# Linear attention and two MLPs on one core: GpSimd's multiplication by the inverted denominators moved four pairs back, with four wide buffers and an unrolled SyncE program

## The diff under test

GpSimd normalises pair u-4 in pair u instead of u-2, from four wide buffers instead of two; VectorE normalises the last four pairs in chunks 2 to 5 of the first MLP block, where it did the last two in chunks 3 and 4. The four buffers lie over the tile `yrow` and the tile `yt`, which are now one and are used later. SyncE's loops over the pairs are written out with constants, and in each pair the spread load (`rec_in`) is issued ahead of the weight pieces' load and of the wait for VectorE's maximum or split, not behind them.

```diff
--- before.py
+++ after.py
@@ -37,7 +37,7 @@
 PT = 2 * MT + 1
 LOW, HIGH = TAIL + 2 * P, 2 * P
 QUARTER = S // 4
-REP, ZW = 32, 2 * DH + 64
+REP, ZW, WIDE = 32, 2 * DH + 64, 4
 GROUPS = [(8, 1), (0, 4), (4, 4)]
 TILES = N // P
 BT = 3
@@ -134,8 +134,9 @@
         w1_sb = [whole[:, 4 * a * UW:(4 * a + 2) * UW].rearrange("p (l c f) -> p l c f", l=2, c=DC) for a in range(2)]
         w2_sb = [whole[:, (4 * a + 2) * UW:(4 * a + 4) * UW].rearrange("p (l c d) -> p l c d", l=2, c=EFC) for a in range(2)]
 
-        yrow_words = sb("yrow", [P, BT, XW // 2])
-        yrow = yrow_words[:].bitcast(F16)
+        y_words = sb("y_words", [P, DC * BN + BT * XW // 2])
+        yrow_words = y_words[:, DC * BN:].rearrange("p (r d) -> p r d", r=BT)
+        yrow = yrow_words.bitcast(F16)
 
         stage = sb("stage", [P, 2, 2, Q])
         stage_all = stage[:].rearrange("p a w n -> p (a w n)")
@@ -158,12 +159,12 @@
         slot_at, slot_gap, slot_count = (table(MAINS) for _ in range(3))
         og_token = table(2).bitcast(I32)
 
-        rec_wide = yrow_words[:].rearrange("p r d -> p (r d)")[:, 0:2 * S].rearrange("p (a n) -> p a n", a=2)
+        rec_wide = y_words[:, 0:WIDE * S]
+        yt = y_words[:, 0:DC * BN].bitcast(F16).rearrange("p (l c n) -> p l c n", l=2, c=DC)
         relu3 = sb("relu3", [P, GB, BN])
         zrow = relu3[:].rearrange("p a n -> p (a n)")[:, 0:XW // 2]
         g_sb = (whole[:, 6 * UW + 4 * DM * BT:6 * UW + 4 * DM * BT + GB * BN].rearrange("p (a n) -> p a n", a=GB),
                 stage_all.bitcast(F16)[:, 6 * DM:6 * DM + GB * BN].rearrange("p (a n) -> p a n", a=GB))
-        yt = sb("yt", [P, 2, DC, BN], F16)
         w_mx = sb("w_mx", [P, 2, 8])
         v_mx = sb("v_mx", [P, PAIRS])
         s_red = sb("s_red", [P, 4])
@@ -395,76 +396,56 @@
                 sp.dma_start(wg_raw[:, :, c * E:(c + 1) * E],
                              (w_gate, w_ogate)[c].rearrange("(c p) e -> p c e", p=P)).then_inc(mlp_loaded, 16)
 
-            def held(x):
-                return x if isinstance(x, int) else sp.snap(x)
-
-            def rec_out(i, k, a):
-                u, made = held(i * 2 + k), held(i * 2 + (k + 1))
-                sp.wait_ge(rec_made, made)
-                sp.dma_start(recs[bass.ds(u, 1), :].rearrange("o (p t) -> (o p) t", t=PT), rec[:, a, :]).then_inc(rec_stored, 16)
-
-            def den_over(i, a):
-                copied = held(i * 2 + (a + 1))
-                sp.wait_ge(low_copied, copied)
-                sp.wait_ge(high_copied, copied)
-                sp.dma_start(rec[:, a, :], den_sb[0:P:REP, a, :].rearrange("g (i t) -> g i t", t=PT)).then_inc(den_moved, 16)
-
-            def rec_in(i, k, a):
-                u, stored_by = held(i * 2 + k), held(i * 32 + (k * 16 + 16))
-                sp.wait_ge(rec_stored, stored_by)
-                if isinstance(u, int) and u == PAIRS - 1:
-                    sp.wait_ge(x_ready, PAIRS - 2)
+            def wide(u):
+                return rec_wide[:, u % WIDE * S:u % WIDE * S + S]
+
+            def rec_out(u):
+                sp.wait_ge(rec_made, u + 1)
+                sp.dma_start(recs[u].rearrange("(p t) -> p t", t=PT), rec[:, u % 2, :]).then_inc(rec_stored, 16)
+
+            def den_over(u):
+                sp.wait_ge(low_copied, u + 1)
+                sp.wait_ge(high_copied, u + 1)
+                sp.dma_start(rec[:, u % 2, :], den_sb[0:P:REP, u % 2, :].rearrange("g (i t) -> g i t", t=PT)).then_inc(den_moved, 16)
+
+            def rec_in(u):
+                sp.wait_ge(rec_stored, u * 16 + 16)
+                if u > 1:
+                    sp.wait_ge(rec_loaded[u % 2], u // 2 * 32)
+                if u >= WIDE:
+                    sp.wait_ge(x_ready, u - WIDE + 1)
                 for hh in range(2):
-                    sp.dma_start(rec_wide[DH * hh:DH * hh + DH, a, :],
-                                 recs[bass.ds(u, 1), S * hh:S * hh + S].to_broadcast([DH, S])).then_inc(rec_loaded[a], 16)
-
-            def next_pair(i, a):
-                pair, head = i * 2 + (a + 2), i * 4 + 2 * (a + 2)
-                if not isinstance(i, int):
-                    pair, head = sp.snap(pair), sp.snap(head)
-                sp.wait_ge(projected, i * 12 + 6 * (a + 1))
-                load_qk(pair, a)
-
-                sp.wait_ge(kv_summed, i * 2 + (a + 1))
-                sp.wait_ge(v_searched, i * 2 + (a + 1))
-                load_v(head, a)
-
-            def first_phase(i, a):
-                later = not isinstance(i, int) or i * 2 + a > 0
-                next_pair(i, a)
-                if later:
-                    rec_out(i, a - 1, 1 - a)
-                den_over(i, a)
-                sp.wait_ge(piece_max, i * 2 + (a + 1))
-                if isinstance(i, int) and i == PAIRS // 4 - 1:
-                    load_pieces(0, a, a)
-                else:
-                    load_pieces(i + 1, a, i * 2 + (a + 2))
-                if later:
-                    rec_in(i, a - 1, 1 - a)
-
-            for a in range(2):
-                first_phase(0, a)
-            with sp.Fori(1, PAIRS // 4 - 1) as i:
-                for a in range(2):
-                    first_phase(i, a)
-            for a in range(2):
-                first_phase(PAIRS // 4 - 1, a)
-            sp.wait_ge(consts_made, 2)
-            for e in range(E):
-                sp.dma_start(rows[e * REGION:e * REGION + P, :], zrow).then_inc(pads_stored, 16)
-            with sp.Fori(PAIRS // 4, PAIRS // 2 - 1) as i:
-                for a in range(2):
-                    next_pair(i, a)
-                    rec_out(i, a - 1, 1 - a)
-                    den_over(i, a)
-                    sp.wait_ge(piece_lo, i * 2 + (a + 1 - PAIRS // 2))
-                    load_pieces(i - (PAIRS // 4 - 1), a, i * 2 + (a + 2 - PAIRS // 2))
-                    rec_in(i, a - 1, 1 - a)
-            for a in range(2):
-                rec_out(PAIRS // 2 - 1, a - 1, 1 - a)
-                den_over(PAIRS // 2 - 1, a)
-                rec_in(PAIRS // 2 - 1, a - 1, 1 - a)
+                    sp.dma_start(wide(u)[DH * hh:DH * hh + DH, :],
+                                 recs[u:u + 1, S * hh:S * hh + S].to_broadcast([DH, S])).then_inc(rec_loaded[u % 2], 16)
+
+            def next_pair(u):
+                sp.wait_ge(projected, u * 6 + 6)
+                load_qk(u + 2, u % 2)
+
+                sp.wait_ge(kv_summed, u + 1)
+                sp.wait_ge(v_searched, u + 1)
+                load_v(2 * u + 4, u % 2)
+
+            for u in range(PAIRS):
+                if u + 2 < PAIRS:
+                    next_pair(u)
+                if u > 0:
+                    rec_out(u - 1)
+                den_over(u)
+                if u > 0:
+                    rec_in(u - 1)
+                if u < PAIRS // 2:
+                    sp.wait_ge(piece_max, u + 1)
+                    piece = (u + 2) % (PAIRS // 2)
+                    load_pieces(piece // 2, u % 2, piece)
+                elif u + 2 < PAIRS:
+                    piece = u + 2 - PAIRS // 2
+                    sp.wait_ge(piece_lo, piece - 1)
+                    load_pieces(piece // 2, u % 2, piece)
+                if u == PAIRS // 2 - 1:
+                    sp.wait_ge(consts_made, 2)
+                    for e in range(E):
+                        sp.dma_start(rows[e * REGION:e * REGION + P, :], zrow).then_inc(pads_stored, 16)
 
 
             w1_v = w1.rearrange("e (c p) f -> e p c f", p=P)
@@ -483,8 +464,8 @@
             sp.wait_ge(num_done, PAIRS)
             for m in range(2):
                 load_unit(0, m, m)
-            rec_out(PAIRS // 2 - 1, 1, 1)
-            rec_in(PAIRS // 2 - 1, 1, 1)
+            rec_out(PAIRS - 1)
+            rec_in(PAIRS - 1)
 
             def turn_y(n):
 
@@ -610,28 +591,29 @@
 
             def normalise(u, a):
                 pool.wait_ge(rec_loaded[a], (u - a) * 16 + 32)
-                nc.gpsimd.tensor_tensor(x_of(u, 0, S), x_of(u, 0, S), rec_wide[:, a, :], ALU.mult).then_inc(x_ready, 1)
+                nc.gpsimd.tensor_tensor(x_of(u, 0, S), x_of(u, 0, S), rec_wide[:, bass.ds(u % WIDE * S, S)], ALU.mult).then_inc(x_ready, 1)
 
             def both(u, a, phase):
                 sums_second(u)
                 if phase:
                     piece_hi_of(u, a)
-                if not isinstance(u, int) or u > 1:
-                    normalise(u - 2, a)
+                if not isinstance(u, int) or u >= WIDE:
+                    normalise(u - WIDE, a)
                 sums_first(u + 1)
 
             def last_pair():
                 sums_second(PAIRS - 1)
                 piece_hi_of(PAIRS - 1, 1)
-                normalise(PAIRS - 3, 1)
+                normalise(PAIRS - 1 - WIDE, 1)
                 nc.gpsimd.partition_all_reduce(warm[:], ones[:, 0:1], P, RMAX)
 
             sums_first(0)
             sums_second(0)
             later_constants()
             sums_first(1)
-            both(1, 1, 0)
-            with pool.Fori(1, PAIRS // 4) as i:
+            for u in range(1, WIDE):
```

(14 more changed lines are left out.)

## The computation

```python
def _attn_ref(q, k, v, w_phi):            # 4 batches x 8 heads, 576 tokens, head width 64, w_phi 64 x 128
    def phi(x):
        proj = np.einsum('bhsd,df->bhsf', x, w_phi)
        proj = proj - np.max(np.abs(proj), axis=-1, keepdims=True)
        return np.concatenate([np.exp(proj), np.exp(-proj)], axis=-1)
    q_p, k_p = (phi(q), phi(k))
    kv = np.einsum('bhsf,bhsd->bhfd', k_p, v)
    z = np.sum(k_p, axis=2)
    num = np.einsum('bhsf,bhfd->bhsd', q_p, kv)
    den = np.einsum('bhsf,bhf->bhs', q_p, z)[..., None] + 1e-06
    return (num / den).astype(np.float32)
...
    x = attn_out.transpose(0, 2, 1, 3).reshape(B * S, H * D)     # 2304 x 512
    h = x @ w_in                                                # 512 x 2048
    x = (h * np.clip(h + 3.0, 0.0, 6.0) / 6.0) @ w_out          # 2048 x 512
    # then a top-1 mixture of 8 experts (512 -> 1024 -> 512) with two gates
```

## Baseline

| | us |
|---|---|
| time, median of 3 (lowest, highest) | 937.9 (935.56, 942.52) |
| the profiled execution: its own time, its span | 939.07, 937.5 |
| busy: TensorE, VectorE, ScalarE, GpSimd | 847.8, 567.4, 388.3, 205.2 |
| attention: last sum of pair 2 and of pair 15 on GpSimd end at (chain of waits) | 40.9, 273.1 |
| from there: 13 pairs in | 232.2 (17.9 each) |
| load of a pair's q and k (`in_qkt`), issue to landing, median | 6.6 |
| granted TensorE clock over the span, share of full speed | 0.942 |

### Its profile

How to read it: one execution, slowest core, us unless ns; L and a number is a source line. 1 busy time by engine, 2 the same in 40 slices (tenths; PEclk the granted TensorE clock), 3 DMA queues, 4 the chain that set the end, 5 groups by cost and what they waited for, 6 DMA issues and landing times.

```text
span 937.5 us, 19633 instructions
## 1 busy us (share of the span) xinstructions
PE 847.8 (90%) x7122; PEld 540.4 (58%) x7123; DVE 567.4 (61%) x1154; ACT 388.3 (41%) x826; POOL 205.2 (22%) x219
## 2 busy tenths in 40 slices
PE   6976886787688999999999999999998999999995
PEld 4654654565554554555545555555676677777773
DVE  4745554555566978989988889885562244322221
ACT  5753544456452655555456556552410111111110
POOL 4435226455650000010010100101021022211100
PEclk9987787778789999999999999999999999999998
DMA  6353455444325457659657656638426193626630
GB/s 208 118 159 96 135 150 158 127 151 137 95 72 206 180 180 223 238 191 260 218 196 258 234 184 209 213 124 336 156 104 239 42 385 100 225 87 239 246 123 13
DMA packets 67453, 164.41 MB, mean 175 GB/s; under 512 B 28614, under 2 KB 32966, under 8 KB 60736
## 3 DMA queue, kind: packets, MB, share of 16 engines
q1 hardware_dynamic: 61472, 146.74, 46.9%
q0 software_dynamic: 5760, 16.80, 5.2%
q10 hardware_dynamic: 160, 0.07, 0.0%
HBM read 114.16 MB, written 47.55 MB: 172 GB/s over the span
## 4 chain that ended last, share of the span: by engine, by line
PE 48%; DVE 13%; POOL 12%; issue 12%; DMA 9%; ACT 3%; SPq 2%; POOLq 0%; ACTq 0%; DVEq 0%
PE ps L896 12%; PE ps L979 11%; PE ps L991 11%; PE ps L885 10%; POOL arena L586 7%; DMA yrow<-recs 4%; DVE arena L1533 3%; DMA arena<-split 3%; POOL arena L602 2%; POOL w_in_sb L608 2%; DVE u_mx L1506 2%; DVE relu L1589 2%; DMA recs<-rec 1%; POOL x_t L613 1%; DVE yrow L1498 1%
## 5 line engine op out<-in xcount | busy, mean ns | idle before, releaser
L885 PE MATMUL ps<-arena,w_in_sb 128*128 128x384 f16 x1152 | 200.9, 326 | 0.2 <-issue 0.2
L896 PE MATMUL ps<-w_out_sb,arena 128*128 128x512 f16 x576 | 171.3, 379 | 8.4 <-DVE stage L1594 8.4
L885 PEld LDWEIGHTS ps<-arena,w_in_sb 128*128 128x128 f16 x1152 | 112.3, 98 | 81.3 <-issue 0.4
L979 PE MATMUL ps<-x_t,arena 128*128 128x128 f16 x2112 | 122.9, 220 | 7.1 <-DMA arena<-split 4.8
L979 PEld LDWEIGHTS ps<-x_t,arena 128*128 128x128 f16 x2112 | 120.5, 99 | 11.5 <-issue 8.4
L1095 ACT ACTIVATE arena<-ps,arena 128x128 f32<-128x128 f32 x288 | 79.6, 383 | 114.0 <-DVE arena L1283 58.0
L991 PE MATMUL ps<-arena,x_t 128*128 128x512 f16 x528 | 117.9, 379 | 0.0
L1258 ACT ACTIVATE x_t<-ps 128x512 f16<-128x512 f32 x54 | 31.6, 596 | 207.4 <-PE ps L979 182.0
L1281 DVE TENSOR_REDUCE arena<-ps 128x8 f32<-128x1024 f32 (+1 forms) x48 | 46.0, 958 | 115.0 <-PE ps L750 114.8
L896 PE MATMUL ps<-w_out_sb,stage 128*128 128x512 f16 x288 | 109.1, 379 | 0.0
L1230 ACT ACTIVATE arena<-relu 128x384 f16<-128x384 f32 x96 | 50.0, 521 | 114.2 <-DVE relu L1589 112.9
(11 more groups left out here) (205 smaller groups left out, 981.6 us busy)
## 6 DMA issues: line engine op xcount, KB each, us to landing
arena<-split SPq DMA_DIRECT2D x36, 1024.0 KB, 6.0
arena<-in_moe_w SPq DMA_DIRECT2D x16, 2048.0 KB, 13.5
split<-arena SPq DMA_DIRECT2D x16, 2048.0 KB, 7.4
arena<-in_qkt SPq DMA_DIRECT2D x15, 576.0 KB, 6.6
stage<-in_moe_w_in SPq DMA_DIRECT2D x16, 512.0 KB, 4.4
stage<-in_moe_w_out SPq DMA_DIRECT2D x16, 512.0 KB, 6.0
x_t<-rows POOLq DMA_DIRECT2D x27, 257.0 KB, 3.0
yrow<-recs SPq DMA_DIRECT2D x32, 144.0 KB, 5.1
```

Of the source, the lines that this page charges most:

```text
L885: last = nc.tensor.matmul(ps[:, HB[f % GB], 0:BN], w_in_sb[:, lw, c, f * P:(f + 1) * P], xt[:, a, lx, c, :], start=c == 0 and lw + lx == 0 ...
L896: last = nc.tensor.matmul(ps[:, YB + r, :], g_sb[lg_][:, f % GB, r * P:(r + 1) * P], w_out_sb[:, lw, f, :], start=f == 0 and lg_ + lw == 0 ...
L979: last = nc.tensor.matmul(ps[:, bank, f % 4 * P:(f % 4 + 1) * P], w1_sb[b][:, lw, c, f * P:(f + 1) * P], xgt[:, a, lx, c, :], start=c == 0 ...
```

## Forecast, written ahead of the run

The prediction took a ring of waits in attention, closed by GpSimd waiting for the spread reciprocals, to bound the kernel. It summed 937.9 - 61 (attention) + 1.5 (VectorE) = 878 us, range 862 to 902 us.

## Measured

Faster: a run takes 5.7% less time than it did.

The changed kernel takes 886.3 us (median; lowest 882.7, highest 889.6), against 939.2 us before in the same measurement: a ratio of 0.943, 95% interval 0.941 to 0.946. It is 53 us faster. The profiled execution took 889.23 us, its span is 887.7 us.

What follows compares the result with a forecast made beforehand.

Steps and rivals of the forecast that it cites:

- the 45 of the wait that went: Attention, 13 pairs: TensorE's waits for GpSimd's sums, 45.4 us in 13 waits, go.
- the distance of four pairs alone: Attention: multiplying four pairs later removes GpSimd's wait for the reciprocals, 115.5 us in all, since they land within two pairs.
- a possible harm: Early spread load and denser traffic delay weight pieces, q and k; time ends near 941 us; chance of slower 0.01.
- part of 2.7 us of TensorE's time in a pair: Attention pairs: without the stops TensorE's clock rises from 0.80 toward 1.00; part of 13.4 against 10.7 us busy returns.
- The new limit: Attention pairs: the q and k load, issued 5.1 us in, taking 6.6, plus TensorE's 1.5, gives about 13 us.
- 13 x 4.7 = 61 us: Attention: the period falls from 17.9 to about 13.2 us in each of 13 pairs, saving 61 us.
- The added VectorE work: First MLP block: two added multiplications, at most 3 us by GpSimd's 1.42 us, cost perhaps 1.5 us.

## Review

### Why the prediction was right, and where it was off

The main cause. Before, GpSimd worked in program order: last sum of pair u, multiplication for pair u-2, first sum of pair u+1. The reciprocals for the multiplication landed too late, so GpSimd stood still for 115.5 us in all, the next sums came late, and TensorE waited 45.4 us for them. The change ends this: TensorE's wait for the sums is 0.8 us, and the 13 pairs from pair 2 to pair 15 take 182.9 instead of 232.2 us. That is 49.3 of the 49.8 us by which the profiled executions differ (the medians differ by 53). By the traces more than half of it is the clock: TensorE is busy 149.9 us in these pairs instead of 178.7, with as many matmuls, and that makes 28.8 us. Its idle time falls by the other 20.5 us, less than the 45 of the wait that went, since it waits more for q and k (17.5 instead of 6.3 us) and for VectorE's work on the projections (16.5 instead of 2.6).

Which part of the change did it. The prediction credited the distance of four pairs alone. With only the distance (the spread load back behind the weight pieces) the kernel took 879.2 us; with only the order (distance two) it took 895.9 us; with neither, but SyncE without loops, 945.5 us; with both, as changed, 886.3 us. So each of the two is enough for most of the gain, and they do not add: 66 us and 50 us alone, 59 us together, counted from 945.5. With the order alone the 13 pairs already take 186.0 us, and most of what is missing there lies in the first MLP block, which takes 75.6 us instead of 65.3 and has VectorE wait 5.9 us for reciprocals. The order is enough since the spread load, issued ahead of 1 MB of weights, is used 3.7 us after its issue instead of 7.7; GpSimd then still waits 69.1 us, but its sums are ready in time and TensorE waits 2.7 us. The prediction saw the order only as a possible harm.

The clock came back, in most pairs. The prediction expected part of 2.7 us of TensorE's time in a pair; over the 13 pairs it was 2.2 us each (28.8 / 13). In pair 13, 12.56 us long, TensorE is busy 10.71 us at a granted clock of 1.00 (2.4 GHz), against 13.4 us at 0.80 before. Over the 13 pairs the mean granted clock rose from 0.80 to 0.93. Nine of them are at 1.00 and four are not: pairs 6, 8, 10 and 14, at 0.79, 0.89, 0.72 and 0.88, and in each of these TensorE had first stood still for 1.6 to 9.9 us. The Trainium skill, "TensorE: Matmul & The Clock Gate", in its section "What's actually happening", puts it so: "the default state is throttled, and activity releases the throttle"; by that rule fewer stops mean fewer slow stretches, and the trace agrees, with 0.93 instead of 0.80.

The new limit was named rightly in part. The prediction said that the load of q and k, issued some 5 us after a pair's start and landing 6.6 us later, would with 1.5 us of TensorE close a pair at about 13.2 us. Twelve of the thirteen pairs take 13.2 us in the mean ((182.9 - 24.2) / 12), and with that load issued one step earlier the kernel took 873.6 us, with no wait for q and k left. But that the mean fits so well is partly luck: the twelve take from 11.6 to 16.4 us, only seven waits for q and k, of 0.2 to 2.0 us, fall in them, and with no such wait left they still take 12.5 us in the mean.

The step that failed is the sum, "13 x 4.7 = 61 us". It gave every pair the new period of 13.2 us. One pair is of another kind: behind its work for pair 7 SyncE issues eight stores of zero rows, 2.1 MB, ahead of the load of q and k for pair 10. Pair 10 took 22.4 us before and takes 24.2 us now, 11.0 more than 13.2. It saved nothing; the other twelve saved 4.3 each (17.5 to 13.2), 51 us. Hence 49.3 instead of 61. The timeline of the changed kernel shows the stores, the load behind them and the projection that waited for it (start, us, engine, line; idle time in brackets):

```profile
126.55 4.89 SPq L448 DMA_DIRECT2D rows<-relu  x8
131.48 0.57 SPq L369 DMA_DIRECT2D arena<-in_qkt  x1
...
143.05 0.80 PE L732 MATMUL ps<-wphi_sb,arena 64*128 64x128 f32 x4 [9.92 <-DMA arena<-in_qkt]
```

Two things make q and k late here: the issuing of the eight stores holds SyncE for 4.9 us before it can issue the load, and the load then takes 11.6 us from its issue to the use, against 7.1 us to landing at the median. In pair 10 TensorE stands still for 9.9 us and is then slower, 14.80 us busy at a clock of 0.72, where pair 13 has 10.71 at 1.00. With the stores moved behind the last load of q and k the kernel took 875.7 us, 10.6 us less, and no pair took 24 us; this shows that the place of the stores costs the time, and not how it divides between the issuing and the queue. The Trainium skill, "DMA: Bandwidth & Descriptors", section "Queues, rings and completion order", states that on each DMA engine descriptors are consumed in ring order; by that rule a load issued behind 2.1 MB on SyncE's queue waits for them to be worked off, and the trace agrees with its 11.6 us.

The added VectorE work. The prediction charged 1.5 us for two more multiplications in the first MLP block. They took 0.75 us each, 1.5 us in all, but the block became 2.1 us shorter. The traces point to the clock again: TensorE is busy 61.35 us in the block at a clock of 1.00, and was 63.30 us at 0.97. No run tested it.

What stays open: why SyncE without loops, with the buffers moved and two more waits ahead of the spread load, costs 0.8% (945.5 against 938.4 us), and whether the early spread load costs something once the distance is four (886.3 us with it, 879.2 without, measured at different times). In the single traces, one pair of the changed kernel took 16.4 us and the same pair with the old order 12.2; this may be one execution's chance.

### What to carry to other kernels

When an engine works in program order, a wait in it matters only by what it delays behind it. Two repairs of one wait (use the data later, or fetch it ahead of bulk traffic on the same queue) do not add: 66 and 50 us alone were 59 together, so try the cheaper one by itself. Compare TensorE's busy time as well as its waits: here 28.8 of 49.3 us were the same matmuls at a higher clock. Before a mean saving is multiplied by the number of rounds, look for the round in which the queue carries something else: here one of thirteen took 11 us more, and moving its stores brought 10.6 us.

### What the runs showed of the hardware

A short stop of TensorE can cost more than its length. In the changed kernel a wait of 2.03 us for q and k was followed by a stretch in which the same matmuls took nearly twice as long (timeline, start, us, engine, line; first after the wait, then in a later pair of the same kernel):

```profile
77.98 0.62 PE L732 MATMUL ps<-wphi_sb,arena 64*128 64x128 f32 x4 [2.03 <-DMA arena<-in_qkt]
...
79.87 1.75 PE L775 MATMUL ps<-ones,arena 128*128 128x32 f32 x8
...
81.55 2.08 PE L732 MATMUL ps<-wphi_sb,arena 64*128 64x128 f32 x16
```

```profile
183.59 0.98 PE L775 MATMUL ps<-ones,arena 128*128 128x32 f32 x8
...
184.50 1.16 PE L732 MATMUL ps<-wphi_sb,arena 64*128 64x128 f32 x16
```

The mean granted clock of that pair was 0.79, a mix of 1.2 and 2.4 GHz, and it lasted 16.4 us where its neighbours took 12.5 and 11.8.

It is not so each time. In the kernel with the distance of four pairs and the spread load back behind the weight pieces, a stop of 1.95 us for the same load left the matmuls behind it at their usual times, and the granted clock of that pair was 1.00:

```profile
52.50 0.49 PE L732 MATMUL ps<-wphi_sb,arena 64*128 64x128 f32 x4 [1.95 <-DMA arena<-in_qkt]
...
53.63 0.98 PE L775 MATMUL ps<-ones,arena 128*128 128x32 f32 x8
54.54 1.16 PE L732 MATMUL ps<-wphi_sb,arena 64*128 64x128 f32 x16
```

Why the one stop was followed by the lower clock and the other was not stays open.
